# Attention ahead of two expert layers: pooled values leave TensorE, one scaling goes to ScalarE, and rows are turned in 64-token pieces

**Profiler page.** The page is one execution under the profiler, slowest core; times in us unless marked ns, Lnnn a source line. Parts: engine busy times, 40 slices in busy tenths (PEclk is TensorE's granted clock), DMA queues, the critical chain, the costliest instruction groups (busy, mean ns, idle before and its releaser), DMA issues.

```text
span 945.7 us, 17468 instructions
## 1 busy us (share of the span) xinstructions
PE 899.5 (95%) x6028; PEld 750.4 (79%) x6034; DVE 538.8 (57%) x783; ACT 511.8 (54%) x882; POOL 134.7 (14%) x227
## 2 busy tenths in 40 slices
PE   7999998799999999999994999999999999999997
PEld 4788876377787777777772889898898898898896
DVE  4667653688987989988994554323323323323222
ACT  2566666488887888888884453323232233232221
POOL 7655542201101101100001100100100100000000
PEclk9999999999999999999997899999999999999999
DMA  7555451517347527351101100200200200100000
GB/s 224 160 196 174 165 178 57 189 36 268 145 190 281 217 82 290 124 211 35 45 11 56 34 1 1 68 1 1 67 0 0 67 0 3 64 0 6 29 1 33
DMA packets 35483, 87.64 MB, mean 93 GB/s; under 512 B 3528, under 2 KB 13608, under 8 KB 31344
## 3 DMA queue, kind: packets, MB, share of 16 engines
q1 hardware_dynamic: 27296, 43.48, 13.8%
q0 software_dynamic: 8144, 43.57, 12.1%
HBM read 68.24 MB, written 18.79 MB: 92 GB/s over the span
## 4 chain that ended last, share of the span: by engine, by line
PE 88%; ACT 3%; DVE 2%; issue 2%; DMA 2%; POOL 1%; SPq 1%; DVEq 0%; POOLq 0%; ACTq 0%
PE banks L797 71%; PE banks L737 2%; PE banks L829 2%; PE banks L673 2%; PE banks L722 2%; PE banks L633 1%; PE banks L684 1%; PE banks L804 1%; PE banks L716 1%; PE banks L641 1%; PE banks L694 1%; PE banks L878 1%; ACT squares L993 1%; PE banks L608 1%; DMA kb<-in_kT 1%
## 5 line engine op out<-in xcount | busy, mean ns | idle before, releaser
L1336 DVE TENSOR_TENSOR elo<-wslot,ehi 128x1024 fp32r<-128x1024 f32 x196 | 237.9, 1224 | 35.2 <-ACT ehi L1038 25.6
L1038 ACT ACTIVATE ehi<-wslot 128x1024 fp32r x196 | 206.3, 1060 | 43.8 <-PE banks L797 34.2
L1426 DVE SCALAR_TENSOR_TENSOR fg<-fraw 128x384 f32<-128x384 f32 x96 | 53.5, 558 | 216.5 <-ACT fraw L1127 216.4
L1127 ACT ACTIVATE fraw<-banks 128x384 f32<-128x384 f32 x96 | 47.2, 492 | 227.3 <-PE banks L797 227.3
L797 PE MATMUL banks<-zhi,winhi 128*128 (+1 forms) x384 | 131.9, 343 | 1.2 <-DVE zlo L1419 1.2
L797 PE MATMUL banks<-zhi,winlo 128*128 (+1 forms) x384 | 130.6, 340 | 0.0
L797 PE MATMUL banks<-zlo,winhi 128*128 (+1 forms) x384 | 130.0, 338 | 0.0
L797 PE MATMUL banks<-wouthi,fhi 128*128 128x512 f32 x288 | 113.2, 393 | 2.6 <-DVE flo L1431 2.5
L797 PE MATMUL banks<-wouthi,flo 128*128 128x512 f32 x288 | 113.9, 395 | 0.0
L797 PE MATMUL banks<-woutlo,fhi 128*128 128x512 f32 x288 | 113.7, 395 | 0.0
L797 PE MATMUL banks<-ehi,xThi 128*128 128x512 f32 x200 | 83.1, 416 | 3.1 <-DVE xTlo L1341 2.6
(11 more groups left out here) (195 smaller groups left out, 1377.5 us busy)
## 6 DMA issues: line engine op xcount, KB each, us to landing
wslot<-in_w POOLq DMA_DIRECT2D x24, 1024.0 KB, 9.3
wslot<-in_w SPq DMA_DIRECT2D x8, 1024.0 KB, 6.2
xr<-xs SPq DMA_DIRECT2D x25, 272.0 KB, 2.8
ys<-y_sb SPq DMA_DIRECT2D x25, 256.0 KB, 2.0
qb<-in_qT SPq DMA_DIRECT2D x16, 288.0 KB, 3.2
kb<-in_kT SPq DMA_DIRECT2D x16, 288.0 KB, 4.0
out_x<-o_sb SPq DMA_DIRECT2D x6, 768.0 KB, 4.5
vwin<-in_vtok SPq DMA_DIRECT2D x16, 245.0 KB
```

Of the source, the lines that this page charges most:

```text
L1038: act.activation(ehi[:, ring_at(k), :], wslot[:, chunk_cols(offs[dt], matrix, half, c)], ACT.Copy).then_inc(s_ehi, 1)
L1127: act.activation(fraw[:, f % 2, :], banks[:, f % 2, 0:TB], ACT.Copy).then_inc(s_fhev, 1)
L1336: dve.tensor_tensor(elo[:, ring_at(k), :], wslot[:, chunk_cols(offs[dt], matrix, half, c)], ehi[:, ring_at(k), :].bitcast(F32), ALU.subtra ...
L1426: dve.scalar_tensor_tensor(out=fg[:, f % 2, :], in0=fraw[:, f % 2, :], scalar=0.01, in1=fraw[:, f % 2, :], op0=ALU.mult, op1=ALU.max).then ...
```

**Timings so far.**

| | before |
|---|---|
| median of three runs | 947.37 us |
| profiled execution, its own time | 947.25 us |
| its span in the profile | 945.7 us |
| TensorE busy | 899.5 us (95%) |
| VectorE busy | 538.8 us (57%) |
| ScalarE busy | 511.8 us (54%) |
| GpSimd busy | 134.7 us (14%) |

**Reference program.**

```python
B, H, S, D = 4, 8, 576, 64;  factor = 4;  Sd = 144
q_d, k_d, v_d = (x.reshape(B, H, Sd, 4, D).mean(axis=3) for x in (q, k, v))
out_d = softmax(q_d @ k_d.T / sqrt(D)) @ v_d            # 144 x 144 scores
out_up = np.repeat(out_d, 4, axis=2)
mask = abs(pos[:, None] - pos[None, :]) < 4             # 7 keys for a query
out_local = softmax(where(mask, q @ k.T / sqrt(D), -1e9)) @ v
x = (out_up + out_local)        # -> tokens (2304 x 512)
x = gate * (relu(x @ w1[e]) @ w2[e])   # e: the best of 8 experts for the token
out = leaky_relu(x @ w_in) @ w_out
```

**Patch.**

- Pooled values are no longer made by TensorE from the windows. A second load brings v with four neighbouring tokens on one partition (vq); GpSimd adds the four to two (pool_v) and VectorE adds the two to one (add_v). The factor 1/4 moves to ScalarE's copy of the pooled output. The keys of the pooled part are cut into 72 + 72 in place of two pieces of 80, of which some are zero or repeated.
- The scaling of the pooled probabilities goes from GpSimd to ScalarE, three activations a step.
- Rows are turned in pieces of 64 tokens that alternate between the halves of the PSUM partitions.
- Pooled scores take 128 queries in one product, and the last 16 of each head from a 64-query product as before.
- The last block of the two heads is put on different halves of the partitions, and its turns are ordered accordingly.
- Of the eight early weight quarters two are loaded in the loop and six behind it; GpSimd's scatters are spread over four steps.

```diff
@@ -52,7 +52,7 @@
 NST = (NJ + 1) // 2
 SW = NST * NKW
 WIN = [min(max(j * QB - HALO, 0), S - NKW) for j in range(NJ)]
-KD = 80
+KD = SD // 2
...
@@ -372,27 +375,44 @@
                 mid = bass.AP(tensor=mid.tensor, offset=mid.offset, ap=[[DM, NKW], [QB * DM, NJ - 2], [1, 2 * D]])
                 sp.dma_start(vwin[:, g % 3, 1:NJ - 1, :], mid).then_inc(s_vw[g % 3], 16)
 
+            def load_vq(g):
+                b, p = divmod(g, NP_)
+                for c in range(2):
+                    rows = vtok[b, c * KD * FACTOR:(c + 1) * KD * FACTOR, p * 2 * D:(p + 1) * 2 * D]
+                    sp.dma_start(vq[g % 2][:, c, :, :], rows.rearrange("(p r) n -> p r n", r=FACTOR))\
+                        .then_inc(s_vq[g % 2], 16)
+
             def load_quarter(e, n):
                 c = n % 2 * WE // 2
                 at0 = e % SLOTS * 2 * WE + n // 2 * WE + c
                 sp.dma_start(wslot[:, at0:at0 + WE // 2], (w1, w2)[n // 2][e][:, c:c + WE // 2])\
                     .then_inc(s_wfirst[e], 16)
 
-            for g in range(3):
-                load_qk(g)
+            load_qk(0)
+            load_qk(1)
+            load_vq(0)
+            load_qk(2)
+            load_vq(1)
             for g in range(3):
                 load_v(g)
             for s in range(NPAIR):
                 sp.wait_ge(s_score, 2 * (s + 1))
                 if s + 3 < NPAIR:
                     load_qk(s + 3)
+                if 2 <= s:
+                    sp.wait_ge(s_vp, s - 1)
+                    load_vq(s)
                 if s >= 4:
                     sp.wait_ge(s_o6, s - 3)
                     load_v(s - 1)
-                if s % 2 == 1:
-                    load_quarter(s // 8, s // 2 % 4)
+                if s in (5, 10):
+                    load_quarter(0, s // 5 - 1)
             sp.wait_ge(s_o6, NPAIR - 3)
             load_v(NPAIR - 1)
+            load_quarter(0, 2)
+            load_quarter(0, 3)
+            for n in range(4):
+                load_quarter(1, n)
...
@@ -491,8 +511,15 @@
                 p_ = pin[:, g % 3].rearrange("p i (s n) -> p (i s) n", n=NKW)
                 r = rs[:, g % 2, 0:2 * NST].unsqueeze(2).broadcast_to([P, 2 * NST, NKW])
                 gp.tensor_tensor(p_, p_, r, ALU.mult).then_inc(s_pm, 1)
-                r = rs[:, g % 2, 2 * NST:].unsqueeze(2).broadcast_to([P, 3, SD])
-                gp.tensor_tensor(pdin[:, g % 3], pdin[:, g % 3], r, ALU.mult).then_inc(s_pdn, 1)
+
+            def pool_v(g):
+
+                gp.wait_ge(s_vq[g % 2], 32 * (g // 2 + 1))
+                if g >= 2:
+                    gp.wait_ge(s_dv, g - 1)
+                v4 = vq[g % 2]
+                gp.tensor_tensor(vpool[:, g % 2, 0], v4[:, 0, 0:2, :], v4[:, 0, 2:4, :], ALU.add)
+                gp.tensor_tensor(vpool[:, g % 2, 1], v4[:, 1, 0:2, :], v4[:, 1, 2:4, :], ALU.add).then_inc(s_vp, 1)
...
@@ -549,13 +564,18 @@
             for s in range(NSTEP):
                 if s + 2 < NPAIR:
                     pool_qk(s + 2)
-                if s >= 10 and (s - 10) % NP_ < 3 and (s - 10) // NP_ < B - 1:
+                if 0 <= s - 1 < NPAIR:
+                    pool_v(s - 1)
+                if s >= 10 and (s - 10) // NP_ < B - 1:
                     b, k = divmod(s - 10, NP_)
                     if k == 0:
                         indices(b)
-                    scatter(b, 2 * k, 2)
+                        scatter(b, 0, TILES[b][1] - TILES[b][0] - NP_ + 1)
+                    else:
+                        scatter(b, TILES[b][1] - TILES[b][0] - NP_ + k, 1)
                 if 0 <= s - 1 < NPAIR:
                     normalise(s - 1)
+            scatter(B - 2, TILES[B - 2][1] - TILES[B - 2][0] - 1, 1)
...
@@ -629,25 +649,26 @@
 
                 def block(i, j):
                     st, r = divmod(j, 2)
+                    if j == NJ - 1:
+                        r = i
                     h = slice(i * D, (i + 1) * D)
                     return pe.matmul(banks[r * QB:(r + 1) * QB, i, st * NKW:(st + 1) * NKW], q[h, j * QB:(j + 1) * QB],
-                                     k[h, WIN[j]:WIN[j] + NKW], start=False, stop=(j >= NJ - 2))
+                                     k[h, WIN[j]:WIN[j] + NKW], start=False, stop=(j in (NJ - 1, NJ - 2 - i)))
 
                 def down(i, c):
                     h = slice(i * D, (i + 1) * D)
-                    c0 = c * QB if c < 2 else SD - QB
-                    rows = slice(c * QB, (c + 1) * QB) if c < 2 else h
-                    at0 = (i if c < 2 else 2) * SD
-                    return pe.matmul(banks[rows, 2, at0:at0 + SD], qs[h, c0:c0 + QB], ks[h, :], start=True, stop=True)
+                    if c == 0:
+                        return pe.matmul(banks[:, 2, i * SD:(i + 1) * SD], qs[h, 0:P], ks[h, :], start=True, stop=True)
+                    return pe.matmul(banks[h, 2, 2 * SD:3 * SD], qs[h, SD - QB:], ks[h, :], start=True, stop=True)
 
                 for i in range(2):
                     mask(i, 0, 0, 0, 1, True)
-                    mask(i, 1, 1, 0, NST, True)
-                    mask(i, 0, 1, 1, NST - 2, False)
-                    mask(i, 0, 2, NST - 1, 1, False)
+                    mask(i, 1, 1, 0, NST - i, True)
+                    mask(i, 0, 1, 1, NST - 2 + i, False)
+                    mask(i, i, 2, NST - 1, 1, False)
                 for j in range(NJ):
-                    if j < 3:
-                        m = down(0, j)
+                    if j in (1, 2):
+                        m = down(0, j - 1)
...
@@ -655,24 +676,10 @@
                         m.then_inc(s_score, 1)
                     if j == NJ - 3:
                         pe.wait_ge(s_sda, g + 1)
-                    if j >= NJ - 3:
+                    if j in (NJ - 3, NJ - 2):
                         down(1, j - NJ + 3)
                     m = block(1, j)
                 m.then_inc(s_score, 1)
-
-            def pool_v(g):
-
-                pe.wait_ge(s_vw[g % 3], 48 * (g // 3 + 1))
-                if g >= 2:
-                    pe.wait_ge(s_xa, g - 1)
-                for kc, col, kind, j, first, last in ((0, 0, 0, 0, True, False), (0, 1, 1, 2, True, False),
-                                                      (0, 2, 1, 4, True, True), (0, 0, 2, 1, False, True),
-                                                      (0, 1, 2, 3, False, True), (1, 0, 2, 5, True, True),
-                                                      (1, 1, 1, 6, True, False), (1, 2, 3, 8, True, True),
-                                                      (1, 1, 2, 7, False, True)):
-                    m = pe.matmul(OB_[32 * col:32 * col + 32, VD_AT + kc * P:VD_AT + (kc + 1) * P], sel[:, kind, :],
-                                  vwin[:, g % 3, j, :], start=first, stop=last)
-                m.then_inc(s_vp, 1)
...
@@ -687,25 +694,25 @@
 
             def turn_second(g):
 
+                pe.wait_ge(s_c1, 2 * g + 2)
+                last = slice((NST - 1) * NKW, NST * NKW)
+                pe.transpose(banks[0:NKW, 4, 0:QB], pin[0:QB, g % 3, 0, last], ident[0:QB, 0:QB]).then_inc(s_t2a, 1)
                 pe.wait_ge(s_pdn, g + 1)
-                pe.wait_ge(s_c1, 2 * g + 1)
                 for kc in range(2):
                     for i in range(2):
                         pe.transpose(banks[0:KD, 3, (2 * kc + i) * P:(2 * kc + i + 1) * P],
-                                     pdin[:, g % 3, i, kc * QB:kc * QB + KD], ident[:])
-                pe.wait_ge(s_c1, 2 * g + 2)
+                                     pdin[:, g % 3, i, kc * KD:(kc + 1) * KD], ident[:])
                 for kc in range(2):
                     pe.transpose(banks[0:KD, 4, P + kc * P:P + (kc + 1) * P],
-                                 pdin[:, g % 3, 2, kc * QB:kc * QB + KD], ident[:])
-                for i in range(2):
-                    m = pe.transpose(banks[0:NKW, 4, i * QB:(i + 1) * QB],
-                                     pin[0:QB, g % 3, i, (NST - 1) * NKW:NST * NKW], ident[0:QB, 0:QB])
-                m.then_inc(s_t2, 1)
+                                 pdin[:, g % 3, 2, kc * KD:(kc + 1) * KD], ident[:])
+                pe.wait_ge(s_t2a, g + 1)
+                pe.transpose(banks[0:NKW, 4, QB:P], pin[QB:P, g % 3, 1, last], ident[QB:P, QB:P]).then_inc(s_t2, 1)
 
             def outputs(g):
 
                 pe.wait_ge(s_c2, g + 1)
-                pe.wait_ge(s_dv, min(g + 2, NPAIR))
+                pe.wait_ge(s_dv, g + 1)
+                pe.wait_ge(s_vw[g % 3], 48 * (g // 3 + 1))
...
@@ -734,8 +741,10 @@
                     pe.wait_ge(s_ent, 1)
                 pe.wait_ge(s_xa, g + 1)
                 for c, (t, lo, hi, tok) in enumerate(pieces(b)[k]):
-                    m = pe.matmul(XROW[lo:hi, c * XC:(c + 1) * XC], xT[:, g % 3, tok:tok + hi - lo], turn[:, p, :],
-                                  start=True, stop=True)
+                    for at in range(lo, hi, QB):
+                        m = pe.matmul(XROW[at:at + QB, c * XC:(c + 1) * XC],
```

(42 more changed lines are left out.)

**Outcome.** The edit cost 1.4% of the run time.

The changed kernel takes 959.73 us (median of 10 runs, 957.24 to 965.51), the kernel before in the same sessions 947.07 us. The ratio is 1.0144, 95% interval 1.0121 to 1.0167: the change costs about 13 us. The profiled execution took 965.28 us with a span of 963.5 us; it lies near the upper end of the runs.

A forecast was written before the change was run, and what follows sets the result against it. TensorE was taken to bound the attention loop's steady part. Nine plain steps give 12.6 us, five with squares 2.5, the drain 2: 17 us, less 4 for start and late weights. 947.4 - 13 = 934 us, 8 in 10 between 927 and 942.

The forecast's parts named there:

- the 0.15: Attention loop, TensorE: four pooled score products instead of six save about 0.15 us a step.
- 1.04 us: Attention loop: time free between ScalarE's exponential and the masks waiting for it, about 0.8 once the row turns shrink.
- the three scalings: Attention loop, ScalarE: three scalings of about 0.29 us each, 0.87 us, placed before the next exponential.
- 4.5: Scalings' cost in the loop: 0.87 us paid in each of five steps with squares, leaving gains of 0.5, not 1.4.
- the first loads: Start of the kernel: 0.6 MB more ahead of the first values, part of a 4 us deduction shared with late weights.
- the late weights: Six weight quarters may hold up the final scatter, within the 4 us; at worst 8 us before expert-stage token loads.
- 1.00 us of a step: Attention loop, TensorE: 18 records of pooled values removed from each step, 1.00 us.
- the forecast 0.3: Attention loop, TensorE: nine half-width row turns take about 1.4 us instead of 0.89 + 0.81, saving 0.3.
- 1.3 us in each of 14 steps: Attention loop, steps 3 to 16: 1.00 us from pooled values and 0.3 from row turns, per step.
- 2 us in the drain: End of the attention loop: the drain gains another 2 us.
- VectorE has room: Attention loop: VectorE gains about 0.35 us of work a step, an estimate, and has room for it.

**Why the prediction was wrong.**

I forecast 934 us, 13 us less; measured were 959.7, 13 us more. A step of the attention loop is called plain when ScalarE computes no squares of rows in it; a wide product is a pooled score product for 128 queries.

**The main cause is the pooled scores.** The prediction said that four pooled score products in place of six save 0.15 us a step. They cost 0.8. That was the step that failed: the 0.15 stood without a row of the trace behind it, and it counted products and not what runs beside them. Before, all 24 products of the scores used 64 rows and 64 columns of the array, and they overlapped: recorded with 0.22 to 0.28 us each, the 24 took 1.53 us together, and masks and scores 1.82. A product for 128 queries uses 64 rows and all 128 columns; it held TensorE for 0.44 us and the product behind it for 0.21, twice a step, and masks and scores took 2.77 us. Undone alone, this part of the change took the changed kernel from 959.7 to 946.6 us, as much as the whole loss, and plain steps from 8.02 to 7.23 us. Put alone into the kernel before, it made that 8.4 us slower, 955.4 us, with plain steps of 9.00 in place of 8.22.

**What is expensive is, as far as the runs tell, the change of shape.** With each wide product issued twice in a row, the second added 0.245 us only, against 0.44 for the first and a wait behind it. By the Trainium skill, page "TensorEngine Tiling (Array Packing)", section "Key Properties", "Changing tiling mode (not just tile) drains the TensorE". The runs agree with it, in that a wide product costs more after a 64x64 one than after another wide one. How the cost is divided between the drain, the wide product's own load of weights and the overlap that it prevents was not measured.

**The scalings were placed in a gap that I had counted too large.** The prediction found 1.04 us between the end of the exponential and the masks that wait for it (the first products of the next step's scores), 0.8 of them still free with the shorter row turns, wanted 0.87 for the three scalings, and let plain steps keep nearly all their gain. From the start of ScalarE's copy of the pooled output to the next masks, TensorE's own work took 2.16 us before. With the shorter turns it takes 1.81, as the kernel with the scaling back on GpSimd shows, so the turns took 0.35 out of this gap and not 0.24; and of the 1.04, 0.14 pass between the end of the exponential and the masks even where nothing else holds them. That leaves about 0.55, and the scalings, 1.01 us themselves, lengthened ScalarE's way by 0.90 (copy to end of the exponential, 2.01 in place of 1.11). The masks now wait for ScalarE in every step. The pooled values that left TensorE had stood ahead of the outputs, outside this gap. With the scaling back on GpSimd alone, the kernel took 951.2 us and plain steps 7.68 in place of 8.02; steps with squares lost 0.7 to 0.9 us, as forecast (0.87). That is 8.6 us where the prediction had counted 4.5.

**The start was under-sized.** The prediction took 4 us for the first loads and the late weights together. The step numbered 5 of 21, counted from 0, began at 48.8 us in place of 41.4. The values of two pairs for the pooled part, 0.59 MB, now stood in the queue ahead of the keys of pair 3, beside the windows that had stood there before; the keys landed at 21.9 us in place of 16.1, GpSimd waited 5.44 us for them, and TensorE, idle from 24.0 to 27.4, was granted 1.2 GHz from 26.3 to 36.5 us. With the first loads in another order, the keys of pair 3 ahead of the second values and of two pairs' windows, the kernel took 953.9 us, 5.8 less, and the clock stayed full there. The late weights, the other half of that term, showed no cost: the last scatter took 2.74 us (2.76 before), and with only the old pooled scores put back, the late weights still there, the stretch from the last step's scores to the first expert product was as long as before, 53.8 us.

**The rest was right in a plain step, and too large in sum.** TensorE was the bound before, the pooled values were worth 1.00 us of a step, and the row turns fell from 1.70 to 1.31 us, 0.39 in place of the forecast 0.3. With the old pooled scores, the scaling on GpSimd and the reordered first loads together, plain steps took 6.91 us in place of 8.22 and the kernel 935.3 us, 1.25% less than before (interval 0.8 to 1.7%). That 935.3 is near the forecast 934 is chance: this kernel pays neither for the scalings nor for the first loads, which the forecast had charged with 4.5 and with part of 4 us. By the prediction's own terms, 1.3 us in each of 14 steps and 2 us in the drain, what is left of the change was worth about 20 us; it was worth 12. Of the ten steps from 5 to 14, four plain ones got their 1.3, but four others, in which VectorE's choice of the experts lies in the chain of waits, gained 0.9 us together, and the drain behind the loop 0.15. The prediction had said that VectorE has room; in this kernel it is busy 54.5 of 60 us in the loop, and one of its small operations took 2.59 us.

**What stays open.** The profiled execution of the changed kernel lost 9.3 us between the last step's scores and the first expert product, with TensorE at 1.2 GHz in most of 136 to 164 us, after it had been busy only 2.48 of 4 us in a step with squares. It took 965.3 us where the median is 959.7, so in most executions this part should be smaller: four of twelve took 964.8 to 965.5 us, at a mean clock of 0.964 to 0.969, the others 957.2 to 961.3, at 0.972 to 0.976. How much of the 13 us it makes up in these was not separated. The same doubt lies on the size of the main cause: the wide scores cost 8.4 us in the kernel before, whose clock stayed full in the loop, and 13.1 us in the changed one. With only the first loads reordered the stretch took 56.4 us; in the profiles with the old pooled scores, with the scaling on GpSimd, or with both and the reordered loads, it took 53.7 to 54.6 us, as before (53.8).

**What to carry to other kernels.**

Fewer and larger products need not be faster when the small ones run side by side on parts of the array: read the length of the whole group of products in the chain, and ask of each new shape what it stops from overlapping. A gap read in the old profile is as long as the work that covers it: before placing new work there, take off what the same change removes from that work, and the time that passes between the last instruction and the one it releases. When one engine's part of every step shrinks, look also at the engine that was second. And loads added at the start are to be placed by who waits first in each engine's order, not only counted in bytes.

**What the runs showed of the hardware that I had not expected.**

- A 64x128 product of 144 float columns among 64x64 products held the chain for 0.44 us, and the product behind it for 0.21; one right behind another of its kind added 0.245.
- TensorE, idle from 24.0 to 27.4 us at the start, was granted 1.2 GHz from 26.3 to 36.5. The step that began at 29.24 took 12.22 us, the same step 8.18 in the kernel before, which had 1.2 GHz for 3.4 us, and 8.94 with the first loads reordered and the clock full; how much of it is the clock and how much waiting was not separated.
- ScalarE's scaling of 128x144 from SBUF to SBUF (three in 1.01 us) is slower than its exponential of the same size from PSUM (three in 0.91 to 0.93).
- A VectorE operation on 32 numbers a partition took 1.03 us in the fastest of these kernels, and up to 1.02 in the loops of the kernel before and of the changed one; the same line took 0.20 us, on 40 numbers, behind the loop. Another, on 40 numbers, took 2.59 us (99.43 to 102.02) in the fastest kernel and 0.37 at most in those two. Beside the long ones GpSimd was at work (68.00 to 69.36 beside 68.39 to 69.42; 99.72 to 101.96 beside the one of 2.59), in the stretch with the short ones it was idle; that the two engines hinder each other is what these times suggest, and no run here isolates it.
